# The experts' loop split at its eighth tile, with the later tiles in a second loop behind one branch

**Profile.** One profiled execution on the slowest core, in us unless ns is written; L12 is line 12 of the kernel. 1 busy time (PEld: TensorE's weight loads), 2 busy tenths in 40 slices (PEclk: granted clock), 3 DMA queues, 4 the chain that ended last, 5 costly groups with the idle time before them and its releaser, 6 DMA issues.

```text
span 796.2 us, 12668 instructions
## 1 busy us (share of the span) xinstructions
PE 717.9 (90%) x4462; PEld 661.6 (83%) x4462; DVE 560.3 (70%) x590; ACT 423.2 (53%) x587; POOL 157.7 (20%) x156
## 2 busy tenths in 40 slices
PE   4999999933899999939799999999999999999997
PEld 3888888932899999937689988888998888899886
DVE  5999999957477667622567777656777765667776
ACT  2344444511544555503686666566666656666660
POOL 3678787812122222210000000000000000000000
PEclk9999999975799999978899999999999999999999
DMA  7587777605566665641000011010101101000101
GB/s 268 179 262 262 262 273 254 210 21 179 164 228 195 238 236 192 212 134 40 1 8 33 0 40 40 0 40 3 36 0 40 40 0 40 0 0 1 41 1 40
DMA packets 40282, 83.83 MB, mean 105 GB/s; under 512 B 4426, under 2 KB 23004, under 8 KB 40258
## 3 DMA queue, kind: packets, MB, share of 16 engines
q1 hardware_dynamic: 33552, 72.36, 27.3%
q0 software_dynamic: 2304, 6.23, 2.3%
q10 hardware_dynamic: 4402, 4.93, 1.8%
HBM read 71.78 MB, written 12.58 MB: 106 GB/s over the span
## 4 chain that ended last, share of the span: by engine, by line
PE 48%; DVE 4%; ACT 2%; issue 1%; ACTq 0%; DVEq 0%
PE ps_h L1355 8%; PE ps_h L1357 8%; PE ps_h L1356 8%; PE ps_res L1371 8%; PE ps_res L1372 8%; PE ps_res L1373 8%; PE ps_h L1346 1%; ACT h L1429 1%; DVE n L1483 1%; DVE n L1481 1%; DVE g_lo L1487 1%; ACT e L1433 0%; DVE g_hi L1485 0%; DVE e L1494 0%; DVE n L1498 0%
## 5 line engine op out<-in xcount | busy, mean ns | idle before, releaser
L1429 ACT ACTIVATE h<-ps_h 128x512 f32<-128x512 f32 x96 | 56.8, 599 | 130.8 <-PE ps_h L1357 109.3
L1371 PE MATMUL ps_res<-both_hi,g_hi 128*128 128x384 f32 x352 | 120.8, 343 | 4.2 <-DVE g_lo L1473 4.2
L1372 PE MATMUL ps_res<-both_lo,g_hi 128*128 128x384 f32 x352 | 120.3, 342 | 0.0
L1373 PE MATMUL ps_res<-both_hi,g_lo 128*128 128x384 f32 x352 | 120.2, 341 | 0.0
L1355 PE MATMUL ps_h<-x_hi,both_hi 128*128 128x512 f32 x288 | 115.0, 399 | 1.9 <-DVE x_lo L1459 1.4
L1357 PE MATMUL ps_h<-x_hi,both_lo 128*128 128x512 f32 x288 | 114.8, 399 | 0.0
L1356 PE MATMUL ps_h<-x_lo,both_hi 128*128 128x512 f32 x288 | 114.7, 398 | 0.0
L1494 DVE TENSOR_SCALAR e<-h 128x2048 f32<-128x2048 f32 x24 | 29.5, 1228 | 86.8 <-ACT h L1429 86.8
L472 ACT ACTIVATE v_bonus<-v_in,bonus 128x48 f32<-128x48 f32 x192 | 45.9, 321 | 83.6 <-DVE x_out L384 69.0
L1498 DVE SCALAR_TENSOR_TENSOR n<-e 128x2048 f32<-128x2048 f32 x24 | 55.0, 2293 | 45.6 <-ACT e L1433 45.6
L1371 PEld LDWEIGHTS ps_res<-both_hi,g_hi 128*128 128x128 f32 x352 | 67.0, 190 | 5.3 <-DVE g_lo L1473 4.6
(11 more groups left out here) (176 smaller groups left out, 1584.7 us busy)
## 6 DMA issues: line engine op xcount, KB each, us to landing
w_in<-in_moe_w SPq DMA_DIRECT2D x18, 1536.0 KB, 6.9
turned_in<-in_turned_rk SPq DMA_DIRECT2D x24, 512.0 KB, 4.0
rk_in<-in_rows_rk SPq DMA_DIRECT2D x24, 384.0 KB, 4.8
v_in<-in_rows_v SPq DMA_DIRECT2D x24, 256.0 KB, 5.2
w_stage<-in_w_pieces SPq DMA_DIRECT2D x24, 256.0 KB, 3.0
x_rows<-x_out ACTq DMA_DIRECT2D x24, 192.0 KB, 3.5
x<-x_rows SPq DMA_DIRECT2D x6, 768.0 KB, 4.6
out_rows<-res SPq DMA_DIRECT2D x24, 192.0 KB, 1.9
```

What stands on the lines that cost most here:

```text
L1371: nc.tensor.matmul(dst, g_hi[:, q % 2, f, toks], wout_hi[:, at, :], start=lead, stop=False)
L1372: nc.tensor.matmul(dst, g_hi[:, q % 2, f, toks], wout_lo[:, at, :], start=False, stop=False)
L1373: mm = nc.tensor.matmul(dst, g_lo[:, q % 2, f, toks], wout_hi[:, at, :], start=False, stop=end)
L1429: nc.scalar.activation(h2[:, q % 2, f, :], ps_h2[f][:], ACT.Copy).then_inc(h2_ready[f], 1)
```

**Old kernel.**

- median of 3 runs: 796.39 us (793.55 to 797.0)
- the profiled execution's own time: 797.97 us
- its span: 796.2 us
- TensorE busy: 717.9 us (90% of the span)
- VectorE, ScalarE, GpSimd busy: 560.3, 423.2, 157.7 us
- experts' products at line 1268: 192, which is 24 for each of 8 tiles, from 202.6 to 335.0 us
- dense layer's first transposes: start at 357.25 us

**Computes.**

```python
def _moe_ref(x, w_skip, w_gate, w1, w2):      # x: 3072 x 384, 8 experts, hidden width 1024
    do_compute = x @ w_skip > 0
    xc = x[do_compute]
    logits = xc @ w_gate
    e_idx = np.argmax(logits, axis=1)
    gate_w = ...                              # softmax weight of the chosen expert
    for e in range(E):
        mask = e_idx == e
        h = np.maximum(xc[mask] @ w1[e], 0.0)
        y[mask] = gate_w[mask, None] * (h @ w2[e])
    out[do_compute] = xc + y
```

**Modification.** Each engine's body for a pair of tiles becomes a function. A first loop runs it for tiles 0 to 7 (`FEW` is 8), still with a test for each tile. One branch on `FEW < n_used` then guards a second loop with a second copy of the body, for tiles 8 to 19. With 8 tiles in use that branch skips the second loop as a whole. The same edit is made on all five engines; TensorE's is shown in full, with SyncE's, and those of GpSimd, ScalarE and VectorE have TensorE's form.

```diff
+    FEW = 2 * -(-E // 2)
...
             n_used = used(sp)
-            with sp.Fori(0, TILES) as t:
+            def tiles(t):
                 with sp.If(t < n_used):
                     load_weights(sp, t + 1)
+
+            with sp.Fori(0, FEW) as t:
+                tiles(t)
+            with sp.If(FEW < n_used):
+                with sp.Fori(FEW, TILES) as t:
+                    tiles(t)
             sp.wait_ge(rows_written, n_used + 2)
             load_rows(sp, 0)
...
-            with pe.Fori(0, TILES, 2) as t0:
+            def tiles(t0):
                 for par in range(2):
                     t = t0 + par
                     with pe.If(t < n_used):
                         first(t)
                         turn_rows(pe, t + 1, 1 - par)
                         second(t)
+
+            with pe.Fori(0, FEW, 2) as t0:
+                tiles(t0)
+            with pe.If(FEW < n_used):
+                with pe.Fori(FEW, TILES, 2) as t0:
+                    tiles(t0)
```

More of the change, by code:

```diff
@@ L1178, in _ @@
             n_used = used(pool)
-            with pool.Fori(0, TILES, 2) as t0:
+            def tiles(t0):
                 for par in range(2):
@@ L1194, in _ @@
                         pool.sem_inc(rows_written, 1)
+            with pool.Fori(0, FEW, 2) as t0:
+                tiles(t0)
+            with pool.If(FEW < n_used):
+                with pool.Fori(FEW, TILES, 2) as t0:
+                    tiles(t0)
         @block.scalar
@@ L1198, in _, with tiles @@
             n_used = used(act)
-            with act.Fori(0, TILES, 2) as t0:
+            def tiles(t0):
                 for par in range(2):
@@ L1218, in _ @@
                         w1_to_high(act, t + 1)
+            with act.Fori(0, FEW, 2) as t0:
+                tiles(t0)
+            with act.If(FEW < n_used):
+                with act.Fori(FEW, TILES, 2) as t0:
+                    tiles(t0)
         @block.vector
@@ L1222, in _, with tiles @@
             n_used = used(dve)
-            with dve.Fori(0, TILES, 2) as t0:
+            def tiles(t0):
                 for par in range(2):
@@ L1252, in _ @@
                                                                  y_tok[:, h, :], ALU.mult, ALU.add).then_inc(y_written[h], 1)
+            with dve.Fori(0, FEW, 2) as t0:
+                tiles(t0)
+            with dve.If(FEW < n_used):
+                with dve.Fori(FEW, TILES, 2) as t0:
+                    tiles(t0)
         @block.tensor
```

**Predicted.** TensorE was taken as the bound while tiles run, untouched by the change; only the gap behind the last tile shrinks, so 796.4 - 2.6 = 793.8 us, range 790.8 to 797.0.

**Outcome.** New time over old: 0.9964, so close to no change.

| | before | after |
|---|---|---|
| median | 797.13 us (792.53 to 798.67, 20 runs) | 793.39 us (789.92 to 795.61, 20 runs) |
| ratio | | 0.9964, 95% interval 0.9952 to 0.9976 |
| span of the profiled execution | 796.2 us | 791.8 us |

The change makes the kernel 0.36% faster: 2.9 us, with an interval of 1.9 to 3.8 us.

What follows compares the result with a forecast made beforehand.

Steps and rivals of the forecast that it cites:

- The saving and its floor: Behind the last tile: TensorE starts at 354.6 instead of 357.25 us, load landing (4.7 us) plus 0.2 hand-over; 2.6 us saved.
- the gap: TensorE's idle stretch behind the last tile, from its last product's end at 344.51 us to next work at 357.25, 12.74 us.
- The price of a test and its owner: In TensorE's idle stretch behind the last tile: twelve failed tests, about 1.03 us each, its own sequencer as releaser; all go.
- GpSimd's slack: At the block's end, after the scatter lands at about 349.5 us: GpSimd has some 5 us for one branch, ample.
- The way to slower: Jump over the second copy lands on unfetched instructions, block's end until 361 us, not 357: about 800.5 us; slower 0.08.
- The clock: Work after the gap at clock 0.50: rise at same moment loses half the saving (795.1); high or earlier, 791 to 793.

**Why the prediction was right, and which step of it failed.**

**Main cause.** The kernel is 2.9 us faster (ratio 0.9964, 0.9952 to 0.9976) because GpSimd no longer steps through twelve failed tests between the landing of the last scatter and the end of the experts' block. The block's end releases TensorE into the dense layer. With the split on GpSimd alone the kernel took 794.5 and 793.13 us in two measurements, beside 796.4 and 795.67 us of the kernel before (the full change, repeated, 794.33 beside 795.67), and the stretch from the issue of the dense layer's first load to its first transpose was 4.79 and 4.86 us in place of 7.56. With the split on the four other engines and not on GpSimd, the kernel took 796.19 us beside 796.4, and that stretch was 7.56 us. With GpSimd's failed tests doubled it was 11.54 us, and the kernel 799.76 us.

**The saving and its floor: right.** The prediction took the landing of the first load as the floor under the gap, 4.7 us behind its issue, and 2.6 us as the saving. In the traces the gap fell by 12.74 - 10.12 = 2.62 us, and its end is now put down to that load. The forecast of 793.8 us stands beside 793.39 measured. Part of that closeness is luck. The prediction subtracted 2.6 us from 796.4, the median of three runs; over 20 runs the kernel before took 797.13, and the gain was 2.9 us by the ratio, and 3.7 between the medians. The engine that it took for the owner of the gap wasn't the one, and the sum held because the edit was made on all engines and because the release from the block's end came 0.8 us ahead of the load.

**The price of a test and its owner: wrong.** The step that failed is "twelve failed tests, about 1.03 us each by an estimate from that gap", with TensorE as their owner. It divided an idle stretch by the number of things known to be in it (12.74 us over twelve is 1.06; how 1.03 came about isn't said). Its unstated premise was that TensorE's tests fill the gap. The sequencer's instructions can be read at the lines of the loop and its test, here before the change, first TensorE (L1289, L1292), then GpSimd (L1180, L1183); the columns are count, ns (min/median/max), first and last start:

```profile
L1289 PEldq COMPARE_BRANCH  x10: 83/214/230, 237.1 to 348.0; - x10
...
L1292 PEldq COMPARE_BRANCH  x20: 67/208/210, 202.2 to 347.6; - x20
```

```profile
L1180 POOLq COMPARE_BRANCH  x10: 48/53/61, 247.3 to 353.8; - x10
...
L1183 POOLq COMPARE_BRANCH  x20: 34/45/50, 203.3 to 353.6; - x20
```

In the median a branch takes TensorE's sequencer 208 to 214 ns and GpSimd's 45 to 53, but TensorE's loop was over at 348.0 us and GpSimd's at 353.8. An iteration of two failed tests takes 1.1 us on TensorE, and 0.66 us on GpSimd. TensorE's six began at 341.6 us, 2.9 us before its last queued product ended, so almost half of their time lay outside the gap. The price on the path was 0.33 us for a test, measured by giving GpSimd twelve more, and a third of what the prediction put down. The Trainium skill, "Advanced Engine Details and Errata", section "Control Flow Timing", gives about 108 ns for a compare-and-branch. This trace has twice that on TensorE and half of it on GpSimd, and the measurement decides.

**The sum as it really ran.** Start times here are those of the sequencers' instructions in the two traces, us from the span's start:

```
                                              before     after
last scatter seen as landed by GpSimd         349.65    348.68
GpSimd through its loop, drain begins         353.87    349.38
GpSimd's drain over                           356.71    352.29
TensorE released from the block's end         356.89    352.47
dense layer's first transpose                 357.25    353.36
```

The loop's rest went from 4.22 to 0.70 us, which is 3.5 us less. Of this the transposes got 2.9 us, counted from the landing of the scatter, since the release now comes at 352.47, ahead of the landing of the load at about 353.3. In the traces the stretch in front, from TensorE's last product to the landed scatter, was 0.3 us longer after (5.44 for 5.14), which leaves the 2.62 us.

**GpSimd's slack: misjudged.** The prediction gave GpSimd "some 5 us for one branch". It left out the drain, 2.84 us before and 2.92 us after, which GpSimd runs at the block's end. The slack of the release against the load is 353.3 - 352.5, about 0.8 us.

**The way to slower: real, but hidden.** The prediction feared that the jump lands on instructions not yet fetched and holds the block's end. On TensorE the branch over the second loop is a single instruction of 5.1 us; on GpSimd, the engine on the path, it is one of 58 ns:

```profile
L1324 PEldq COMPARE_BRANCH  x1: 5107/5107/5107, 340.2 to 340.2; - x1
```

```profile
L1205 POOLq COMPARE_BRANCH  x1: 58/58/58, 348.9 to 348.9; - x1
```

The same branch took 50 to 72 ns on SyncE, ScalarE and VectorE. A stall of TensorE's size on GpSimd would have outweighed the 3.5 us that it saved; none came, and why TensorE alone stalled wasn't tried. A 16 KB instruction transfer runs within TensorE's stall, from 342.95 us for 0.93 us. The Trainium skill, "Runtime: NRT & Kernel Launch", section "Instruction fetch mechanics", says that a taken branch whose target lies outside the engine's instruction window has to wait for a fetch of the target's page; the trace fits that rule, with a transfer inside the stall, but the transfer covers 0.93 of the 5.1 us and the rest isn't explained. The stall costs nothing here, as the sequencer got there while products were still queued (they end at 343.24), and reached the block's end at 345.4, 4.0 us ahead of GpSimd. With the split on all engines but GpSimd the same stall was 4.58 us, and the stretch from the load's issue to the first transpose was that of before.

**The clock: no effect of the change shown.** The prediction saw that the first work behind the gap stays at half clock and that part of the saving might go there. TensorE ran its first products at 0.63 us each (0.40 later) until about 365.4 us before and until about 362.9 after, so at a granted clock of 0.50 for 8.1 us and 9.5 us behind its first transpose. By our estimate the 1.4 us more at 1.2 in place of 2.4 GHz cost at most 0.7 us. Against that, a later stretch at 0.50 is shorter after (390.2 to 393.6 us, before 392.7 to 399.4). The first low stretch lasted 9.3 us in a repeat of the full change, and 3.2 and 7.5 us in two executions with the split on GpSimd alone, so no share of the gain is put down to the clock.

**What to carry to other kernels.**

At the end of a block, look for the engine that reports last, and read it from the sequencers' own drains and not from the engine whose idle time is large. Here failed tests of a loop cost time only on the engine that reached the block's end last, the one that waits for the last store. The branch over a second copy of the body stalled TensorE for some 5 us and no other engine, so look at that branch on the engine on the path before you trust a split. The split on GpSimd alone brought all of the gain that shows.

**What the runs showed of the hardware that was not expected.**

- The same branch costs differently by engine, in the median: 208 to 214 ns on TensorE, 45 to 53 ns on GpSimd.
- The branch over the second loop took 5.11 and 5.33 us on TensorE in two executions of the full change, and 58 ns on GpSimd in both.
- GpSimd's drain at the block's end takes 2.84 to 2.92 us in all the kernels shown, whether it begins 0.7 us after its last scatter has landed or 8.2 us (with the tests doubled), so it isn't waiting for the scatter. It is now the longest piece between that landing and the block's end; what fills it wasn't tried.
- The wait of SyncE at the block's end is put down to TensorE's sequencer in the view of waits (`SPq L1297 <- PEq L1297: 6.7, 1, 6.7`), though TensorE had reported at 348.1 us and GpSimd came last by 3.2 us. At this meeting of all engines the releaser named isn't the one that came late.
